# First w3·w_out block folded in plain fp32, w_out split behind the first softmax, and later loads held until pair 0's values

**Profiler page.** One profiled execution on the slowest core, in us unless ns is written; L12 is line 12 of the kernel. 1 busy time (PEld: TensorE's weight loads), 2 busy tenths in 40 slices (PEclk: granted clock), 3 DMA queues, 4 the chain that ended last, 5 costly groups with the idle time before them and its releaser, 6 DMA issues.

```text
span 696.0 us, 16104 instructions
## 1 busy us (share of the span) xinstructions
PE 672.0 (97%) x6029; PEld 609.0 (87%) x6030; DVE 396.4 (57%) x946; ACT 266.4 (38%) x596; POOL 166.5 (24%) x181
## 2 busy tenths in 40 slices
PE   6699999999999999999999999999999999999995
PEld 4588888899899899899899898887979999989894
DVE  7666776843147457367377288644728557356370
ACT  4455565642222213123122124325626655355340
POOL 3478876430000100100100302044030330312101
PEclk9799999999999999999999999999999999999998
DMA  8678977640310110200200440525556466375401
GB/s 285 185 194 237 249 223 199 148 127 0 122 47 1 28 17 0 34 11 0 45 0 0 126 186 16 153 59 191 168 174 238 154 224 238 105 252 178 136 27 39
DMA packets 45461, 83.82 MB, mean 120 GB/s; under 512 B 10858, under 2 KB 19052, under 8 KB 45296
## 3 DMA queue, kind: packets, MB, share of 16 engines
q1 hardware_dynamic: 40928, 72.26, 34.6%
q0 software_dynamic: 4496, 11.07, 5.0%
HBM read 73.83 MB, written 11.18 MB: 122 GB/s over the span
## 4 chain that ended last, share of the span: by engine, by line
PE 94%; DVE 2%; issue 1%; ACT 1%; DMA 1%; POOL 0%; SPq 0%; POOLq 0%; DVEq 0%
PE ps L820 29%; PE ps L939 16%; PE ps L931 15%; PE ps L862 14%; PE ps L702 6%; PE ps L765 3%; PE ps L727 2%; PE ps L748 2%; PE ps L777 2%; PE ps L717 2%; PE ps L744 1%; PE ps L921 1%; DVE w_s L1333 1%; PE ps L990 1%; DMA w_r<-in_w3t 1%
## 5 line engine op out<-in xcount | busy, mean ns | idle before, releaser
L820 PE MATMUL ps<-x_s,w_s 128*128 128x384 f32 x1152 | 201.8, 335 | 0.0
L820 PEld LDWEIGHTS ps<-x_s,w_s 128*128 128x128 f32 x1152 | 199.8, 188 | 0.6 <-issue 0.2
L939 PE MATMUL ps<-w_s,h_s 128*128 128x512 f32 x504 | 116.9, 391 | 0.9 <-DVE h_s L1333 0.9
L931 PE MATMUL ps<-x_s,w_s 128*128 128x256 f32 (+2 forms) x768 | 110.0, 303 | 3.0 <-issue 1.6
L931 PEld LDWEIGHTS ps<-x_s,w_s 128*128 128x128 f32 x768 | 108.4, 190 | 4.5 <-issue 3.3
L939 PEld LDWEIGHTS ps<-w_s,h_s 128*128 128x128 f32 x504 | 93.9, 188 | 20.3 <-DVE h_s L1333 1.1
L862 PE MATMUL ps<-w3o_s,h_s 128*128 128x512 f32 x432 | 101.0, 392 | 0.0
L862 PEld LDWEIGHTS ps<-w3o_s,h_s 128*128 128x128 f32 x432 | 80.4, 188 | 16.3
L1490 DVE CUSTOM_DVE_ANT_0 junk<-x_sb,wg 128x512 f32<-128x512 f32 x128 | 88.2, 689 | 4.1 <-DVE logits L1490 1.3
L1483 DVE TENSOR_TENSOR p_sb<-a_sb,ps 128x384 f32<-128x384 f32 x48 | 26.7, 555 | 110.1 <-ACT a_sb L1185 105.5
L1333 DVE TENSOR_TENSOR w_s<-e_raw,w_s 128x512 fp32r<-128x512 f32 (+1 forms) x96 | 81.1, 867 | 6.7 <-ACT w_s L1203 4.4
(11 more groups left out here) (149 smaller groups left out, 674.4 us busy)
## 6 DMA issues: line engine op xcount, KB each, us to landing
e_raw<-in_ew SPq DMA_DIRECT2D x16, 2048.0 KB, 8.4
qk_b<-in_qk SPq DMA_DIRECT2D x16, 582.0 KB, 5.8
v_b<-in_v SPq DMA_DIRECT2D x16, 288.0 KB
x_rows<-x_sb SPq DMA_DIRECT2D x18, 256.0 KB, 5.0
w_r<-in_w3t SPq DMA_DIRECT2D x16, 256.0 KB, 3.3
vw_b<-in_vwin SPq DMA_DIRECT2D x16, 240.0 KB, 4.0
vw_b<-in_vwin SPq DMA_DIRECT2D x16, 192.0 KB, 4.4
w_r<-in_wo SPq DMA_DIRECT2D x8, 256.0 KB, 7.0
```

What stands on the lines that cost most here:

```text
L820: mm = nc.tensor.matmul(ps[:, 2 * (f % 2) + w, 0:C], w_s[:, s, col:col + P], x_s[:, r, k, :], start=(k == 0 and n == 0), stop=(k == KD - 1 ...
L931: mm = nc.tensor.matmul(ps[:, f % 2, 0:width], w_s[:, s, k * FF + f * P:k * FF + (f + 1) * P], x_s[:, r, k, c0:c0 + width], start=(k == 0 ...
L939: mm = nc.tensor.matmul(ps[:, 4 + m, :], h_s[:, s, f, P * m:P * (m + 1)], w_s[:, r, col:col + D], start=(f == 0 and n == 0), stop=(f == KF ...
```

**Starting point.**

| what | before |
|---|---|
| median of 3 runs | 698.15 us (698.03 to 698.26) |
| the profiled execution | 697.72 us, span 696.0 us |
| TensorE matmul (PE) busy | 672.0 us, 97% of the span |
| TensorE weight load (PEld) | 609.0 us, 87% |
| VectorE (DVE) / ScalarE (ACT) / GpSimd (POOL) | 396.4 / 266.4 / 166.5 us |
| chain that ended last | PE 94%, DVE 2%, issue 1%, ACT 1%, DMA 1% |

**Reference program.**

```python
def sm_attn(q, k, v):                     # softmax(q k^T / sqrt(D)) v
    ...
# attention, (B, H, S, D) = (4, 8, 576, 64)
q_d, k_d, v_d = (t.reshape(B, H, S // 4, 4, D).mean(axis=3) for t in (q, k, v))
out_up = np.repeat(sm_attn(q_d, k_d, v_d), 4, axis=2)
out_local = masked softmax attention, |i - j| < 4
x = (out_up + out_local)                  # as 2304 rows of 512
# dense block: w1, w2 (512 x 1024), w3 (1024 x 1024), w_out (1024 x 512)
h = ((x @ w1) * (x @ w2)) @ w3
x = h @ w_out
# routed block: 8 experts, each row to the argmax of x @ w_gate
y = gate * (np.maximum(x[e] @ w1[e], 0) @ w2[e])
```

**Patch.** Block 0 of w3 times w_out is multiplied in fp32 from the loaded tiles (`half_fold_whole`), one matmul for each block of 128 rows where three fp32r ones were. So the high and low parts of the first w3 tiles fall away, and their counters change by two. The high parts of w_out 2 to 7 are cast after pair 0's exponentials, and all low parts of w_out are made after pair 0's softmax, each half not before that half of block 0 is folded. On TensorE the transposes of pair 0 come ahead of the scores of pair 1; on VectorE, `s_olfree` is raised before pair 1's normalisations. On the DMA queue, the loads of pair 1's values and of the first two w1 pieces wait for pair 0's local values (`s_pvl`), and `next_qk(3, 1)` comes after `load_half(1, 1, 1)`. On ScalarE, in each pair of the loop, the last transpose copies and the cast of a folded block now come before the cast of the w1 piece.

```diff
--- before.py
+++ after.py
@@ -248,7 +248,7 @@
         s_wo = [sem(f"s_wo{i}") for i in range(KF)]
         s_w3 = [sem(f"s_w3_{i}") for i in range(2)]
         s_wohi, s_wolo = sem("s_wohi"), sem("s_wolo")
-        s_w3hi, s_w3lo0, s_w3lo = sem("s_w3hi"), sem("s_w3lo0"), sem("s_w3lo")
+        s_w3hi, s_w3lo = sem("s_w3hi"), sem("s_w3lo")
         s_half = sem("s_half")
         s_offset, s_band, s_plzero = sem("s_offset"), sem("s_band"), sem("s_plzero")
         s_w2raw = [sem(f"s_w2raw{q}") for q in range(W2_Q)]
@@ -392,9 +392,11 @@
             load_half(1, 0, 0)
             load_vw(0, 0)
             load_v4(0, 0)
-            next_qk(3, 1)
             sp.wait_ge(s_half, 2)
             load_half(1, 1, 1)
+            next_qk(3, 1)
+
+            sp.wait_ge(s_pvl, 1)
             load_vw(1, 1)
             load_v4(1, 1)
             load_w1(0, 0)
@@ -538,7 +540,7 @@
                 nc.gpsimd.tensor_tensor(vm[b][:], half_v[:, :, 0], half_v[:, :, 1], ALU.add).then_inc(s_vm, 1)
 
             def w3_lo(h, q):
-                po.wait_ge(s_w3hi, h + 1)
+                po.wait_ge(s_w3hi, h - 1)
                 nc.gpsimd.tensor_tensor(w3_s[q][:, LO], w3_r[q][:], w3_s[q][:, HI].bitcast(F32), ALU.subtract
                                         ).then_inc(s_w3lo, 1)
 
@@ -694,10 +696,18 @@
         @block.tensor
         def _(pe):
 
-            def half_fold(f, part, q, bank, first=False):
+            def half_fold_whole(part, bank):
+
+                pe.wait_ge(s_w3[part], 16)
                 for k in range(HK * part, HK * (part + 1)):
-                    if first:
-                        pe.wait_ge(s_wolo, k + 1)
+                    pe.wait_ge(s_wo[k], 16)
+                    mm = nc.tensor.matmul(ps[:, bank, :], w3_r[part][:, k - HK * part, :], w_r[:, W2 + D * k:W2 + D * (k + 1)],
+                                          start=(k == 0), stop=(k == KF - 1))
+                mm.then_inc(s_half, 1)
+
+            def half_fold(f, part, q, bank):
+                pe.wait_ge(s_wolo, HK * (part + 1))
+                for k in range(HK * part, HK * (part + 1)):
                     for n, (s, r) in enumerate(PARTS):
                         mm = nc.tensor.matmul(ps[:, bank, :], w3_s[q][:, s, k - HK * part, :],
                                               w_s[:, r, W2 + D * k:W2 + D * (k + 1)],
@@ -801,13 +811,11 @@
                     transposes(i + 1, 1 - b, (1, 2))
 
             scores(0, 0, 0)
-            pe.wait_ge(s_w3lo0, 1)
-            half_fold(0, 0, 0, 5, first=True)
-            pe.wait_ge(s_w3lo0, 2)
-            half_fold(0, 1, 1, 5, first=True)
-            scores(1, 1, 0)
+            half_fold_whole(0, 5)
+            half_fold_whole(1, 5)
             pe.wait_ge(s_const, 1)
             transposes(0, 0, (0, 1, 2))
+            scores(1, 1, 0)
             with pe.Fori(0, KF - 1) as j:
                 for b in range(2):
                     pair(2 * j + b, b, j)
@@ -1147,22 +1155,18 @@
                     act.wait_ge(s_vm, PAIRS)
                     act.wait_ge(s_sl, PAIRS)
                     chunk_hi(0)
+                if ahead:
+                    copy_transposes(i + 1, (1, 2))
+                if fold and b == 1:
+                    fold_hi(n + 1, FOLD_BANK)
                 if piece:
                     piece_hi(i, b, n)
-                if fold and b == 1:
-                    fold_hi(n + 1, FOLD_BANK)
-                if ahead:
-                    copy_transposes(i + 1, (1, 2))
-
-            w3_hi(0, 0)
+
+            exp_local(0, 0)
             wo_hi(0)
-            exp_local(0, 0)
             wo_hi(1)
             exp_means(0, 0)
-            wo_hi(2)
-            wo_hi(3)
-            w3_hi(1, 0)
-            for i in range(HK, KF):
+            for i in range(2, KF):
                 wo_hi(i)
             fold_hi(0, 5)
             w3_hi(0, 1)
@@ -1333,12 +1337,9 @@
                 return tt(o, whole, hi.bitcast(F32), ALU.subtract)
 
 
-            def w3_lo(h, q):
-                dve.wait_ge(s_w3hi, h + 1)
-                lo(w3_s[q][:, LO], w3_r[q][:], w3_s[q][:, HI]).then_inc(s_w3lo0, 1)
-
             def wo_lo(i):
                 dve.wait_ge(s_wohi, i + 1)
+                dve.wait_ge(s_half, i // HK + 1)
                 cols = slice(W2 + D * i, W2 + D * (i + 1))
                 lo(w_s[:, LO, cols], w_r[:, cols], w_s[:, HI, cols]).then_inc(s_wolo, 1)
 
@@ -1445,25 +1446,21 @@
                 t = band[quarter * LW:(quarter + 1) * LW]
                 out_of_row = t[:, 0:1, 0:PAD] if quarter % 2 == 0 else t[:, last:last + 1, KW - PAD:KW]
                 nc.vector.memset(out_of_row, NEG).then_inc(s_band, 1)
-            w3_lo(0, 0)
             dve.wait_ge(s_band, 7)
             dve.wait_ge(s_plzero, 2)
             max_local(0, 0)
-            wo_lo(0)
             max_means(0)
-            wo_lo(1)
-            wo_lo(2)
-            wo_lo(3)
-            w3_lo(1, 1)
-            for i in range(HK, KF):
-                wo_lo(i)
             norm_local(0, 0)
             norm_means(0, 0)
+            for i in range(KF):
+                wo_lo(i)
             fold_lo(0, 5)
-            softmax(1, 1)
-            norm_means(1, 1)
+            max_local(1, 1)
+            max_means(1)
             dve.wait_ge(s_foldfree, 1)
             nc.vector.sem_inc(s_olfree, 1)
+            norm_local(1, 1)
+            norm_means(1, 1)
             with dve.Fori(0, 2) as batch:
                 for hp in range(HP):
                     pair(batch * HP + hp, hp % 2, hp, batch)
```

**Forecast.** TensorE was taken to set the pace during attention, about 7.7 us a pair. 698.15 - 7.6 (hole) - 0.5 (start) + 18.4 (waits) gave about 708.5, shaded to 708 us, 8 times in 10 between 700 and 719.

**Effect.** Change in run time: +5.0%.

The changed kernel takes 734.04 us (median of 4, 730.13 to 736.03) against 698.20 us: ratio 1.0503, 95% interval 1.0457 to 1.0548. The profiled execution took 734.47 us, with a span of 732.6 us.

A forecast was written before the change was run, and what follows sets the result against it.

The forecast's parts named there:

- the chain and its price as a wait: In eight pairs, the late w1 cast delays GpSimd's sums; TensorE waits 2.0 us in even, 2.6 in odd pairs: 18.4 us.
- the clock behind the waits: Slower TensorE clock after the eight new waits: no term in the sum, only a side case above 720 us.
- above 720: Side case in the loop over pairs: the new waits also lower TensorE's clock, and the kernel takes above 720 us.
- the gain of the closed hole: Pair 0: holding back loads closes TensorE's hole, gaining 4.2 us and about 3.4 us of slow clock, together 7.6 us.
- instructions arriving late behind the loads: Pair 0: the reading of TensorE's 4.2 us hole, since it waits for nothing the profile shows while DMA engines are 95% busy.
- an even start: Start of the kernel: nearly even, 0.5 us gained; one fp32 product replaces three, but VectorE still makes eight low parts before the second softmax.

**Why the prediction had the direction and missed the size.**

The kernel became 35.8 us slower (734.04 against 698.20 us). The cause is the order on ScalarE: the cast of the w1 piece now follows the last transpose copies, and in odd pairs the cast of the folded block too. GpSimd makes the piece's low part from that cast, and only after it the sums of the next pair's values, for which TensorE waits. With the old order put back alone the changed kernel took 701.5 us; with the new order alone the kernel before took 736.9 us; with the new order kept but the sums moved ahead of the piece's low part it took 697.9 us.

**Right: the chain and its price as a wait.** The prediction priced the wait at 2.0 us in even and 2.6 us in odd pairs, eight times, 18.4 us. The trace has eight waits of 20.7 us together, 2.27 us each where no folded block's cast stands ahead and 2.8 to 3.1 us where one does. The reason given for each wait, that it counts from the end of the pair before and so isn't won back, also held: eight waits stand one behind another.

**The step that failed: the clock behind the waits was put at nothing.** The sum of the prediction, 708.5 us, had no term for it and gave no reason for that; the prediction only named "above 720" for the case that the waits lower the clock, outside its range of 700 to 719 us. That is what happened. Each wait brought TensorE's granted clock from 1.00 to 0.50, the lower of its two levels (1.2 instead of 2.4 GHz), and the matmuls behind it ran at that for 3.4 to 6.7 us. Over seven pairs the matmuls took 68.8 instead of 53.2 us of busy time: 15.6 us beside 18.0 us of idle time, nearly as much again as the waits. When 11 unused products were put into each wait but the last, the clock stayed at 1.00, the seven pairs fell from 87.2 to 72.8 us and the kernel from 734.0 to 724.8 us, although it did more work. Behind the last wait, left empty at 2.8 us, it fell in the same execution. So it is the idle time in the waits that lowers the clock; the rest of the change stood in that run unaltered. The Trainium skill (TensorE: Matmul & The Clock Gate, Part 1: The HAM clock gate) says that "the default state is throttled, and activity releases the throttle". The trace agrees: 0.50 behind a wait of 3.11 us, 1.00 where the wait was filled. The price was to be read in the profile before: behind the hole of 4.2 us in pair 0 the clock stood at 0.53 for 7.3 us. The prediction counted that price for the hole it took away and left it out for the eight it made.

**Wrong: the gain of the closed hole.** The prediction gave back 7.6 us, 4.2 for the hole in pair 0, in which TensorE stood still while the DMA engines were full, and 3.4 for the slow clock after it; holding back later loads was to close the hole. Of this, nothing could be measured in the kernel's time. With the held loads alone in the kernel before, the time was unchanged, ratio 0.9994 (0.9967 to 1.0021). The hole closed, and pair 0's product with the summed values came 4.7 us earlier, but the loads came later and filled the DMA engines (share 1.01) in the next pair. There the w1 piece landed late; behind its cast TensorE waited 0.9 us for the last transpose copies and 2.2 us for the sums, and the slow clock (0.62) followed these waits instead. In the changed kernel with the old order a hole of 3.2 us stood at 34 us, among the held loads. The load held back was moved, not removed. In the changed kernel itself the slow clock stayed as well: 0.60 over the 7.3 us behind pair 0's values, for TensorE now stood still at other places ahead of them, last for 1.7 us.

That the holes are instructions arriving late behind the loads is argued, not shown: no run removed the loads themselves. The traces hold a sign of it. In each of the four holes in the middle of a group of products (4.2 us in the kernel before, 3.9 us there with the new order alone, 3.2 us in the changed kernel with the old order, 1.3 us in the changed kernel with the sums moved ahead) TensorE resumes 1.3 to 1.5 us after a 16 KB transfer of the instruction queue (q8) has ended, in the kernel before at 29.68 us after one from 27.00 to 28.22 us. Other such transfers pass without a hole.

**Wrong in part: an even start.** For the work ahead of pair 0's values half a microsecond of gain was counted. The fold of block 0 ended 1.4 us earlier (16.6 against 18.0 us), but pair 0's local values started 2.4 us later (26.8 against 24.4 us). The eight low parts of w_out on VectorE, which now stand as one block ahead of pair 1's softmax, took 8.8 us there, and the first transposes' copies waited behind a cast of a w3 tile that was still loading (TensorE waited 2.3 us for them). Without the hole, the values were still done 1.65 us earlier (28.64 against 30.29 us).

The account of the 36.6 us of span: 1.65 us less up to pair 0's product with the summed values, 2.1 us more to pair 1's, where the first wait stands against the slow stretch of before, 33.6 us more in the seven pairs, 2.3 us more in the slow stretch behind the last wait, and 0.2 us after that. Of the 25.5 us between the predicted sum and the measured time, about 18 are thus the clock (15.6 and 2.3), about 6 the gains at the start (some 1.8 us came of the 8.1 counted), and about 2 the longer waits.

**What to carry to other kernels.**

Before an instruction is moved down an engine's stream, follow what it feeds on the next engine, and what stands behind that in the next engine's own order: here the sums, which needed nothing of the piece, were delayed by it. A wait of 2 to 3 us on TensorE that comes back in each turn is to be priced with the slow matmuls after it: here 15.6 us on top of 18.0 us. And a burst of loads that was held back here only collided later; look at what needs it, and what else is running by then.

**What the runs showed that had not been expected.**

Unused work in a wait made the changed kernel faster, though not as fast as the kernel before: 66 fp32r products of 128x512 added to seven pairs took 14.4 us off them, with the clock at 1.00 instead of 0.77.

VectorE and GpSimd both ran slower side by side at the start. In the changed kernel the low parts of w_out on VectorE took 1.15 us in the median (0.68 to 1.76), where before they took 0.685 us in the median, and the one of them that ran beside a sum on GpSimd 1.64 us. GpSimd's first sum beside them took 1.69 us, where undisturbed ones take 1.15 us. The Trainium skill (SBUF — State Buffer, Who interferes with whom) says that a VectorE instruction with two inputs in SBUF contends with a GpSimd instruction that reads SBUF; these durations fit that, and no run took the two apart.

```profile
L1337 DVE TENSOR_TENSOR w_s<-w_r,w_s x8: 678/1150/1758, 13.3 to 21.4; 128x512 fp32r<-128x512 f32 x8
```

```profile
L1333 DVE TENSOR_TENSOR w_s<-w_r,w_s x7: 683/685/1641, 11.7 to 15.3; 128x512 fp32r<-128x512 f32 x7
```

The first row is that of the changed kernel, the second that of the kernel before: VectorE's line by minimum, median and maximum in ns.
